# Weighted-value products of a head pair issued two tiles at a time instead of one behind every score tile

**Profiler page.** One profiled execution on the slowest core, in us unless ns is written; L12 is line 12 of the kernel. 1 busy time (PEld: TensorE's weight loads), 2 busy tenths in 40 slices (PEclk: granted clock), 3 DMA queues, 4 the chain that ended last, 5 costly groups with the idle time before them and its releaser, 6 DMA issues.

```text
span 1264.9 us, 23852 instructions
## 1 busy us (share of the span) xinstructions
PE 1230.1 (97%) x9008; PEld 1129.3 (89%) x9008; DVE 535.7 (42%) x1160; ACT 457.1 (36%) x889; POOL 278.5 (22%) x257
## 2 busy tenths in 40 slices
PE   5899999999999999999999999999999999999998
PEld 4666666665799999999999999999999999999997
DVE  6889889887362222222222326242222212122221
ACT  5787787787532121212121224322121202111120
POOL 4666667665350000000000015330000000000000
PEclk9999999999999999999999999999999999999999
DMA  5455554452421010100101034311011010101011
GB/s 126 99 124 129 124 132 120 108 125 76 116 98 39 2 37 0 37 10 27 37 0 37 0 88 117 122 51 39 4 35 37 0 37 0 37 0 37 0 20 19
DMA packets 114775, 71.05 MB, mean 56 GB/s; under 512 B 62640, under 2 KB 99504, under 8 KB 114736
## 3 DMA queue, kind: packets, MB, share of 16 engines
q1 hardware_dynamic: 114576, 70.21, 21.8%
q10 hardware_dynamic: 160, 0.30, 0.1%
HBM read 47.48 MB, written 14.16 MB: 49 GB/s over the span
## 4 chain that ended last, share of the span: by engine, by line
PE 88%; DVE 5%; issue 3%; ACT 2%; POOL 1%; DMA 0%; SPq 0%; ACTq 0%; DVEq 0%; POOLq 0%
PE psum L616 16%; PE psum L618 16%; PE psum L617 16%; PE psum L631 8%; PE psum L633 8%; PE psum L632 8%; PE psum L524 5%; PE psum L495 5%; PE psum L545 4%; DVE row_sum_eps L882 2%; DVE probs L873 2%; ACT probs_t L716 1%; PE psum L550 1%; ACT probs L708 0%; PE psum L574 0%
## 5 line engine op out<-in xcount | busy, mean ns | idle before, releaser
L616 PE MATMUL psum<-xs_hi,w_hi_a 128*128 128x288 f32 x1024 | 303.1, 296 | 0.0
L617 PE MATMUL psum<-xs_lo,w_hi_a 128*128 128x288 f32 x1024 | 302.1, 295 | 0.0
L618 PE MATMUL psum<-xs_hi,w_lo_a 128*128 128x288 f32 x1024 | 301.2, 294 | 0.0
L957 DVE TENSOR_TENSOR h_raw<-silu,psum 128x288 f32<-128x288 f32 x192 | 87.2, 454 | 483.4 <-PE psum L618 463.2
L787 ACT ACTIVATE silu<-psum 128x288 f32<-128x288 f32 x192 | 79.1, 412 | 541.4 <-PE psum L618 541.3
L631 PE MATMUL psum<-h_hi,wo_hi 128*128 128x288 f32 x768 | 227.1, 296 | 0.0
L633 PE MATMUL psum<-h_hi,wo_lo 128*128 128x288 f32 x768 | 226.5, 295 | 0.0
L632 PE MATMUL psum<-h_lo,wo_hi 128*128 128x288 f32 x768 | 226.2, 294 | 0.0
L618 PEld LDWEIGHTS psum<-xs_hi,w_lo_a 128*128 128x128 f32 x1024 | 192.8, 188 | 0.0
L616 PEld LDWEIGHTS psum<-xs_hi,w_hi_a 128*128 128x128 f32 x1024 | 191.9, 187 | 0.4 <-issue 0.4
L617 PEld LDWEIGHTS psum<-xs_lo,w_hi_a 128*128 128x128 f32 x1024 | 192.2, 188 | 0.0
(11 more groups left out here) (68 smaller groups left out, 1572.4 us busy)
## 6 DMA issues: line engine op xcount, KB each, us to landing
k_raw<-kT SPq DMA_DIRECT2D x30, 288.0 KB, 4.5
q_stack<-q_split SPq DMA_DIRECT2D x60, 144.0 KB, 2.5
w_raw<-wg SPq DMA_DIRECT2D x24, 256.0 KB, 4.2
w_raw<-wv SPq DMA_DIRECT2D x24, 256.0 KB, 4.6
w_raw<-wo SPq DMA_DIRECT2D x24, 256.0 KB, 2.8
x_raw<-x SPq DMA_DIRECT2D x8, 576.0 KB, 4.4
y<-sq_y SPq DMA_DIRECT2D x8, 576.0 KB, 3.3
x_raw<-y SPq DMA_DIRECT2D x8, 576.0 KB, 4.2
```

The source lines that it names most:

```text
L616: pe.matmul(dst, w_hi, xs_hi[:, k, :], start=(k == 0), stop=False)
L617: pe.matmul(dst, w_hi, xs_lo[:, k, :], start=False, stop=False)
L618: mm = pe.matmul(dst, w_lo, xs_hi[:, k, :], start=False, stop=(k == KT - 1))
L957: dve.tensor_tensor(h_raw[:, f % 2, :], silu[:, f % 2, :], psum[:, V_BANK + f % 2, 0:CH], ALU.mult).then_inc(s_h, 1)
```

**Timings so far.**

| | us |
|---|---|
| time, median of 3 runs (lowest, highest) | 1266.07 (1265.38, 1266.3) |
| span of the profiled execution | 1264.9 |
| PE busy over the span | 1230.1 (97%) |
| 94 to 169 us (attention): PE / DVE / ACT / POOL busy | 72.31 / 66.89 / 59.74 / 51.39 of 75.00 |
| chain that ended last | PE 88%, DVE 5%, issue 3%, ACT 2%, POOL 1% |
| granted TensorE clock, 94 to 169 us | 1.00 |

**Task.**

```python
def _attn_ref(q, k, v, tau):            # batch 4, heads 8, seq 576, head_dim 64, float32
    scores = (1.0 / np.sqrt(64)) * np.matmul(q, k.transpose(0, 1, 3, 2))
    thresh = np.max(scores, axis=-1, keepdims=True) - tau
    scores = np.where(scores >= thresh, scores, -1000000000.0)
    scores = scores - np.max(scores, axis=-1, keepdims=True)
    attn = np.exp(scores)
    attn = attn / (np.sum(attn, axis=-1, keepdims=True) + 1e-09)
    return np.matmul(attn, v)

def reference(...):
    x = attention output as (2304 tokens, 512)
    x = (silu(rmsnorm(x) @ w_gate) * (rmsnorm(x) @ w_val)) @ w_out      # d_ff 1536
    return (silu(x @ w2_gate) * (x @ w2_val)) @ w2_out                  # d_ff 1536
```

**Modification.** In four places a unit of weighted values moves ahead of the score tile, and of the transpose group, that it used to follow: v1 goes behind v0, v3 behind v2, v6 behind v5 and v8 behind v7. The entries that they leave hold a score tile and a transpose group alone. All matmuls, their operands, buffers and waits stay the same; ScalarE's table and all else are untouched.

```diff
-TENSOR_ORDER = (("q", "t0", "v0", "t1"), ("q", "v1", "t2"), ("q", "v2", "t3"),
-                ("q", "t4", "v3", "v4", "t5"), ("q", "v5"), ("t6", "q", "v6", "t7"),
-                ("q", "v7", "t8"), ("q", "v8", "t9"), ("q", "t10", "v9"))
+TENSOR_ORDER = (("q", "t0", "v0", "v1", "t1"), ("q", "t2"), ("q", "v2", "v3", "t3"),
+                ("q", "t4", "v4", "t5"), ("q", "v5", "v6"), ("t6", "q", "t7"),
+                ("q", "v7", "v8", "t8"), ("q", "t9"), ("q", "t10", "v9"))
```

**Estimate beforehand.** TensorE was taken to pace the 14 steps; -0.64 + 0.69 made +0.05 us a step, 0.7 us over 14 steps, which hidden waits might give back: 1266.0 us, no measurable change, range 1261.0 to 1271.5 us.

**Outcome.** The kernel needs nearly the same time, 0.48% less.

| | before | after |
|---|---|---|
| time, median | 1266.17 us | 1260.03 us |
| lowest to highest | 1265.38 to 1266.3 | 1259.87 to 1260.06 |
| ratio, 95% interval | | 0.9952, [0.9941, 0.9964] |
| span of the profiled execution | 1264.9 us | 1258.2 us |
| TensorE busy | 1230.1 us | 1220.9 us |

The page of the profile says that TensorE, with the same 9008 matmuls and 9008 weight loads, is busy for 9.2 us less, while the busy times of VectorE and ScalarE change by less than 4 us. The granted clock in the attention (94 to 169 us) is 1.00 after as before.

The account below looks back on a forecast made before the run.

Parts of the forecast that it names:

- TensorE paces the step, except at that tile: In the 14 steps with scores, TensorE sets the pace; its wait for VectorE's mask before one score tile loses 0.70 us.
- v8 fills the wait and wins 0.64 us a step: The value group pulled ahead of the score tile that waited 0.70 us for VectorE fills that wait with its 0.64 us.
- three new waits for the single transpose bank give 0.69 us back: At three emptied places transposes come 1.12 us apart, the bank needs 1.35: about 0.23 us wait each, 0.7 a step.
- what a second value unit costs: Where a value group moves behind another, it was priced at the same 0.64 us as a group alone.
- The way to the other side: Later score tile delays exponential, key split and masks: 0.35 to 0.7 us a step, up to 1275 us; slower: chance 0.30.

**Why the prediction was wrong.**

Score tiles are numbered so that the first "q" of the order table is tile 1, the eighth tile 8, and the last tile 0 of the next pair.

**The cause of the 6.1 us.** TensorE has a unit of weighted values (v8) to do where it used to stand waiting for VectorE's mask ahead of the ninth score tile, and does not have to do it later. Moving that unit alone gave 6.8 us (1259.04 against 1265.82 us, ratio 0.9947 [0.993, 0.9964]). Moving it into the same gap without joining it to another unit gave 7.7 us (1258.16 us, ratio 0.994 [0.9924, 0.9957]). The other three moves alone cost 1.3 us (1267.17 us, ratio 1.001 [1.0001, 1.002]). And with the wait for VectorE taken away by an edit to ScalarE's order, 1255.42 us (ratio 0.9921 [0.9904, 0.9937]), the whole change on top took 1254.8 us (ratio 0.9912 [0.9895, 0.9929]): nothing that stands out of the intervals was left for it to win.

**That TensorE paces the step, except at that tile: half right.** It does so from tile 1 to tile 7. Behind that VectorE sets the time: in the kernel before, tile 8 waited 0.70 us, and with v8 moved alone tiles 8 and 0 issued 0.06 and 0.07 us after the masks that free their banks.

**That v8 fills the wait and wins 0.64 us a step: right, and the cause of the gain.** With that move alone a step fell from 18.94 to 18.43 us; 0.51 us of the 0.64 came through, as VectorE's next mask then held tile 0.

**That three new waits for the single transpose bank give 0.69 us back: the step that failed.** It was forecast that transposes which lose the value unit between them would wait 0.23 us each, at three places, and that this would cancel the gain. Waits for the bank came at two of the three, of 0.29 to 0.30 us (a score tile takes 0.64 us to transposes whose bank is free and 0.93 us there), so each was larger than priced; but they did not add up to a loss. At the first place, tile 1 to tile 3, an older wait of 0.12 us one transpose group earlier went away and the value unit cost less behind another: 4.09 us before, 4.05 after. At the third, tile 5 to tile 7, 0.15 us were lost, in front of a tile that had to wait for VectorE anyway. At the fourth, transpose group t9 had no wait at all (0.64 us behind its score tile), and the wait of t10, which was there before, vanished: from score tile to transposes it took 0.93 us before and 0.62 us after. There VectorE spaces the score tiles by about 1.5 us (266.17 to 267.70 us), and the bank, which turns round in 1.35 us, is free in time. With v8 moved in the kernel whose keys are copied sooner, where VectorE holds no tile, t9 did wait (0.93 us). A minimum distance was charged in a stretch where another engine's spacing was already longer than it.

**A term left out: what a second value unit costs.** It was priced at 0.64 us as a group of its own; behind another unit it adds 0.48 us (two take 1.12 us to the next issue). That is 0.16 us for each of the four units that move, and it shows in tile 3 to tile 5, 4.94 to 4.79 us, a stretch in which no wait of transposes or score tiles changes. It did not make the gain: with three of the four moved, v8 left in place, the kernel was slower (1267.17 us), and with v8 moved but joined to nothing the whole gain was there. The Trainium skill, "TensorEngine Tiling (Array Packing)", section "Key Properties", says that changing the tiling mode drains TensorE. In the trace value units are 128 by 64 and transposes 128 by 128, so a unit moved behind another leaves out at least one such change, and that it costs 0.16 us less agrees with the page. No run here changed the mode alone, so what the 0.16 us consist of stays open.

**The way to the other side: right in mechanism, small in size.** It was said that a later score tile would delay the exponentials, the copy of the next keys and with it VectorE. That holds for the second place: v3 ahead of tile 4 makes that tile 0.48 us later, and only 0.31 us return by tile 8 (8.85 us behind tile 4 instead of 9.16 us). The difference, 0.17 us, is what that place cost a step, and the first three moves together cost 0.13 us, not 0.35 to 0.7 us. The forecast's own sum for this, up to 10 us, would have reached 1276 us, past the 1271.5 us at which its range ended.

**What made VectorE late.** Its addition of a constant to 128x5 row sums took 1.86 us because it ended only with GpSimd's 2.66 us subtraction on the next keys (269.04 and 269.02 us). With ScalarE's copy that GpSimd waits for put one place sooner, the addition took 1.17 us, tile 8 had no wait, and the kernel took 1255.42 us, ratio 0.9921 [0.9904, 0.9937]. In the last step with scores, where GpSimd has no such subtraction to do, the same addition took 0.17 us. The Trainium skill, "SBUF — State Buffer", section "SBUF: two separate sides", describes a port pair that GpSimd shares with VectorE instructions of certain kinds (those in a two-port mode, or with two inputs in SBUF) as an exclusive lock, held for a whole instruction. Both traces agree, as the small instruction ended 0.02 and 0.04 us after the large one; in which mode it ran no trace shows. This wait had been read from the trace as a fact about VectorE; it came from an order on ScalarE, and taking it away won 10.4 us (1255.42 against 1265.82 us), more than the change.

**What to carry to other kernels.**

Work moved into a place where an in-order engine already waits for another is won, up to the length of that wait and less what the next wait takes (here 0.51 of 0.64 us a step); shortening work ahead of such a place only lengthens the wait, so ask for each saving which wait comes next behind it. When a wait is filled, redo the sum of all that follows at the spacing of the engine that now sets the pace: minimum distances that bound before may bind no more. And follow a late engine back to the instruction that made it late: a five-element instruction of 1.86 us is a sign of a collision, and moving what it collided with gave more than filling the gap that it left.

**What the runs showed of the hardware.**

A unit of four 128x64 value matmuls takes 0.64 us to the next transposes when it stands alone and adds 0.48 us behind another; score matmuls take 0.71 us to a value unit and 0.64 us to transposes whose bank is free. VectorE's addition to 128x5 numbers took 0.17 us in the step without GpSimd's subtraction, and 1.86 to 2.20 us beside it in the kernels before and after, ending each time within 0.04 us of it. VectorE's mask was not stretched: begun at 274.73 us inside the subtraction (274.08 to 276.72 us, in the kernel with the keys copied sooner), it took its usual 0.81 us. Nor was the row maximum, 0.76 us from 274.06 us.
